# A recurrence kernel with new job lists, three unread products and an earlier sigmoid table

## The diff under test

The four lists are replaced. The work in them is the same, except for three `warm` words (two in LATE, one in LAST): at each, TensorE first multiplies the identity into the bank of the next job with 256 columns, and that job then overwrites it. In STEP the first outputs `y` stand between the two state products `xn`, the `gram` products stand between the block products `mj` of the two halves, and the first `pu` stands ahead of the second `mt`. For outputs ahead of state products, the copy of `tb` now waits for `xn` as well. In LAST, `rows:0:0:1` stands in front of the last three outputs, and a one-element sigmoid moves from the start of `channels` to the job `late`.

```
--- before.py
+++ after.py
@@ -43,49 +43,49 @@
...
 STEP = """
-sat:0:0:0 ta:1:0:0 sat:0:0:1 sa:0:0:1 ta:1:0:1 tb:1:1:3 sa:0:0:0 scan:2:0:0 ta:1:0:3 ta:1:0:2 st:0:0:0:0 st:0:0:0
-akv:1:0:0:0 akv:1:0:0 st:0:0:1:0 st:0:0:1 sa:0:0:3 tb:1:1:2 akv:1:0:1:0 akv:1:0:1 scan:2:0:2 st:0:0:2:0 st:0:0:2
-st:0:0:3:0 akv:1:0:2:0 akv:1:0:2 st:0:0:3 akv:1:0:3:0 scan:2:0:3 sub:1 scan:2:0:1 sa:0:0:2 tb:1:1:1 tb:1:1:0 fetch:0
-akv:1:0:3 xn:0:0:0 xn:0:0:1 y:0:0:0:0 y:0:0:0 y:0:0:1:0 y:0:0:1 sub:1 tb:1:0:0 tb:1:0:1 y:0:0:2:0 y:0:0:2 xt:0:0:1
-tb:1:0:3 sub:1 halve:0 sat:0:1:1 sub:1 sub:1 put:0 at:2:0:0 sub:1 sub:1 keys:2:0:2 sat:0:1:0 sub:1 y:0:0:3:0 y:0:0:3
-chunk:1:0:0 xt:0:0:0 sa:0:1:0 sa:0:1:1 sa:0:1:3 st:0:1:1:0 keys:2:0:0 st:0:1:1 sub:1 tb:1:0:2 sa:0:1:2 st:0:1:0:0
...
-xn:0:1:1 y:0:1:0:0 put:1 y:0:1:1:0 ends:2:0:0 y:0:1:2:0 y:0:1:1 y:0:1:0 gram:2:1:0:0 sub:1 fetch:2 sub:1 sub:1
-gram:2:1:1:0 unsplit:1:0:0 y:0:1:2 eye:2:0:0 gram:2:0:0:0 y:0:1:3:0 gram:2:1:0 gram:2:1:1 gram:2:0:0 y:0:1:3 diag:1:0:0
-halve:2 gram:2:1:2:0 gram:2:1:3:0 gram:2:1:3 gram:2:1:2 gram:2:0:1:0 gram:2:0:1 mj:1:0:0:0 mj:1:0:1:0 mj:1:0:1 mj:1:0:0
-gram:2:0:3:0 gram:2:0:2:0 gram:2:0:2 gram:2:0:3 mt:1:0:0:0 mt:1:0:0 decays:2:0:3 decays:2:0:1 put:2 xt:0:1:0 pu:1:0:0
-pu:1:1:0 mt:1:0:1:0 mt:1:0:1 pu:1:0:1 split:2:0:0 decays:2:0:0 sub:2 sub:2 decays:2:0:2 pu:1:1:3 sub:2 pu:1:1:2 xt:0:1:1
...
+ta:1:0:0 sat:0:0:1 sat:0:0:0 sa:0:0:1 sa:0:0:0 scan:2:0:0 ta:1:0:3 tb:1:1:3 st:0:0:0:0 st:0:0:0 akv:1:0:0:0 akv:1:0:0
+ta:1:0:1 st:0:0:1:0 st:0:0:1 sa:0:0:3 sub:1 tb:1:1:2 akv:1:0:1:0 akv:1:0:1 scan:2:0:2 st:0:0:2:0 ta:1:0:2 st:0:0:2
+st:0:0:3:0 akv:1:0:2:0 scan:2:0:3 st:0:0:3 akv:1:0:2 akv:1:0:3:0 scan:2:0:1 sa:0:0:2 tb:1:1:0 akv:1:0:3 xn:0:0:0
+y:0:0:0:0 xn:0:0:1 y:0:0:1:0 tb:1:1:1 y:0:0:0 fetch:0 y:0:0:1 tb:1:0:0 tb:1:0:1 y:0:0:2:0 tb:1:0:3 y:0:0:2 sub:1
...
+y:0:1:1:0 ends:2:0:0 y:0:1:2:0 sub:1 y:0:1:1 xn:0:1:0 eye:2:0:0 y:0:1:0 xn:0:1:1 sub:1 gram:2:1:0:0 gram:2:1:1:0
+unsplit:1:0:0 y:0:1:2 gram:2:0:0:0 y:0:1:3:0 gram:2:1:0 gram:2:0:0 gram:2:1:1 diag:1:0:0 y:0:1:3 gram:2:1:3:0
+gram:2:1:2:0 halve:2 gram:2:1:3 gram:2:1:2 gram:2:0:1:0 gram:2:0:1 mj:1:0:1:0 mj:1:0:1 gram:2:0:3:0 mj:1:0:0:0
+gram:2:0:2:0 gram:2:0:2 gram:2:0:3 mt:1:0:0:0 fetch:2 mt:1:0:0 xt:0:1:0 mj:1:0:0 pu:1:0:0 mt:1:0:1:0 put:2 mt:1:0:1
+pu:1:0:1 pu:1:1:0 decays:2:0:0 pu:1:1:3 split:2:0:0 decays:2:0:3 sub:2 xt:0:1:1 decays:2:0:2 sub:2 pu:1:0:2 sub:2
+pu:1:0:3 pu:1:1:2 sub:2 weights:3:0:0 sub:2 decays:2:0:1 sub:2 sub:2 sub:2 pu:1:1:1 sub:2 sub:2 sub:2 sub:2 sub:2 sub:2
...
 """
 LATE = """
-fetch:0 sat:0:0:0 ta:1:0:0 sub:1 sub:1 sub:1 sub:1 sat:0:0:1 sa:0:0:1 ta:1:0:1 sub:1 sub:1 sub:1 tb:1:1:3 sa:0:0:0
-ta:1:0:3 ta:1:0:2 sub:1 sub:1 sub:1 st:0:0:0:0 st:0:0:0 akv:1:0:0:0 akv:1:0:0 st:0:0:1:0 st:0:0:1 sub:1 sa:0:0:3
-tb:1:1:2 akv:1:0:1:0 akv:1:0:1 st:0:0:2:0 st:0:0:2 sub:1 halve:0 put:0 fetch:1 st:0:0:3:0 akv:1:0:2:0 akv:1:0:2 st:0:0:3
-sub:1 akv:1:0:3:0 sa:0:0:2 tb:1:1:1 tb:1:1:0 akv:1:0:3 xn:0:0:0 xn:0:0:1 y:0:0:0:0 y:0:0:0 sub:1 y:0:0:1:0 y:0:0:1 sub:1
-tb:1:0:0 tb:1:0:1 y:0:0:2:0 y:0:0:2 xt:0:0:1 halve:1 put:1 fetch:2 tb:1:0:3 sat:0:1:1 sat:0:1:0 y:0:0:3:0 y:0:0:3
-chunk:1:0:0 unsplit:1:0:0 xt:0:0:0 sa:0:1:0 sa:0:1:1 sa:0:1:3 mj:1:0:0 st:0:1:1:0 st:0:1:1 mj:1:0:1 tb:1:0:2 sa:0:1:2
-diag:1:0:0 st:0:1:0:0 st:0:1:3:0 st:0:1:0 mt:1:0:0 st:0:1:2:0 st:0:1:2 mt:1:0:1 st:0:1:3 xn:0:1:0 xn:0:1:1 y:0:1:0:0
-y:0:1:1:0 y:0:1:2:0 y:0:1:1 y:0:1:0 halve:2 put:2 y:0:1:2 y:0:1:3:0 y:0:1:3 xt:0:1:0 pu:1:0:0 pu:1:1:0 pu:1:0:1 pu:1:1:3
-pu:1:1:2 xt:0:1:1 pu:1:0:3 pu:1:0:2 pu:1:1:1 chunk:1:1:0
+sub:1 sub:1 ta:1:0:0 sub:1 sat:0:0:1 fetch:0 sat:0:0:0 sub:1 ta:1:0:1 sub:1 sub:1 sub:1 sub:1 sa:0:0:1 tb:1:1:3 sa:0:0:0
+tb:1:1:2 ta:1:0:3 ta:1:0:2 warm:0:0:2 sub:1 sub:1 put:0 st:0:0:0:0 st:0:0:0 akv:1:0:0:0 sub:1 st:0:0:1:0 akv:1:0:0
+st:0:0:1 sa:0:0:3 akv:1:0:1:0 st:0:0:2:0 st:0:0:2 akv:1:0:1 sub:1 halve:0 fetch:1 tb:1:1:0 sub:1 st:0:0:3:0 akv:1:0:2:0
+warm:0:0:2 akv:1:0:2 st:0:0:3 akv:1:0:3:0 sa:0:0:2 tb:1:1:1 akv:1:0:3 xn:0:0:0 xn:0:0:1 y:0:0:0:0 y:0:0:0 sub:1
+y:0:0:1:0 tb:1:0:3 y:0:0:1 tb:1:0:0 tb:1:0:1 y:0:0:2:0 xt:0:0:1 put:1 chunk:1:0:0 sub:1 y:0:0:2 fetch:2 sat:0:1:1
+y:0:0:3:0 y:0:0:3 halve:1 sat:0:1:0 xt:0:0:0 unsplit:1:0:0 sa:0:1:0 sa:0:1:1 sa:0:1:3 mj:1:0:0 st:0:1:1:0 st:0:1:1
+mj:1:0:1 st:0:1:3:0 st:0:1:0:0 st:0:1:0 sa:0:1:2 mt:1:0:0 st:0:1:2:0 st:0:1:3 tb:1:0:2 xn:0:1:1 mt:1:0:1 st:0:1:2
+diag:1:0:0 xn:0:1:0 y:0:1:0:0 y:0:1:1:0 y:0:1:2:0 y:0:1:1 pu:1:0:0 y:0:1:0 halve:2 y:0:1:3:0 y:0:1:2 y:0:1:3 pu:1:1:0
+pu:1:0:1 pu:1:1:3 xt:0:1:1 put:2 pu:1:0:3 pu:1:0:2 pu:1:1:2 pu:1:1:1 xt:0:1:0 chunk:1:1:0
 """
 LAST = """
-sat:0:0:0 sat:0:0:1 sa:0:0:1 st:0:0:0 sa:0:0:0 xn:0:0:0 sa:0:0:2 st:0:0:1 y:0:0:0 tables:0:0:0 sat:0:1:0 sa:0:0:3
-y:0:0:1 st:0:1:0 xt:0:0:0 xn:0:0:1 y:0:1:0 st:0:0:3 st:0:0:2 y:0:0:3 y:0:0:2 rows:0:0:0 sat:0:1:1 st:0:1:2 late:0:0:1
-st:0:1:1 xt:0:0:1 st:0:1:3 y:0:1:1 y:0:1:2 y:0:1:3 rows:0:0:1
+sat:0:0:0 sa:0:0:1 sat:0:0:1 sa:0:0:0 xn:0:0:0 st:0:0:1 y:0:0:0 warm:0:0:2 st:0:0:0 tables:0:0:0 sat:0:1:0 y:0:0:1
+sa:0:0:2 st:0:0:3 sa:0:0:3 xt:0:0:0 xn:0:0:1 st:0:1:0 y:0:1:0 st:0:0:2 y:0:0:3 y:0:0:2 rows:0:0:0 sat:0:1:1 st:0:1:2
+late:0:0:1 rows:0:0:1 y:0:1:1 xt:0:0:1 st:0:1:3 st:0:1:1 y:0:1:2 y:0:1:3
 """
 
 
...
-NOT_PSUM = ("part", "chunk", "weights", "fetch", "halve", "put", "tables", "rows", "late", "scan", "at", "decays", "keys", "ends", "eye", "split", "sub", "unsplit", "diag")
+NOT_PSUM = ("part", "warm", "chunk", "weights", "fetch", "halve", "put", "tables", "rows", "late", "scan", "at", "decays", "keys", "ends", "eye", "split", "sub", "unsplit", "diag")
 
 
...
@@ -617,6 +617,8 @@
                     act.wait_ge(s_x, 2 * (2 * g - 3))
                 for k in range(2):
                     nc.scalar.copy(w_end[:, g % 2, k:HEADS:2, :], whole_pcs[C * k:C * k + D, :, :, 0]).then_inc(s_end, 1)
+            if stage == "late":
+                nc.scalar.activation(inv_d[0:1, 0, 0:1], ident[0:1, 0:1], ACT.Sigmoid)
             if stage == "rows":
                 cols = slice(HALF * b, HALF * b + HALF)
                 act.wait_ge(s_xin[b], 48)
@@ -681,8 +683,10 @@
             elif stage == "tb":
 
                 if g and c == 0:
+                    fill_of(act, ("xn", g - 1, 0, b // 2))
                     fill_of(act, ("y", g - 1, 0, b))
                 if g > 1 and c == 1:
+                    fill_of(act, ("xn", g - 2, 1, b // 2))
                     fill_of(act, ("y", g - 2, 1, b))
                 nc.scalar.activation(kb_tok[:, kb_slot(g, c), heads, :], half, ACT.Copy,
                                      scale=sign[:, 0:1]).then_inc(drained[bank], 1)
@@ -726,11 +730,14 @@
         pe.wait_ge(s_const, 16 * 4)
         mm = nc.tensor.matmul
         begun = {}
+        unread = 0
         for job in order:
             final = job[0] != "part"
             if not final:
                 job, portion, portions = job[1:]
             stage, g, c, b = job
+            if stage == "warm":
+                unread = b
             if stage in NOT_PSUM:
                 continue
             bank, n = place[job]
@@ -741,6 +748,11 @@
             if n > 1 and lo == 0:
 
                 pe.wait_ge(drained[bank], n - 1)
+            if unread and lo == 0:
+
+                mm(t[:, 0:128 * unread], ident[:, :], ident[:, :].unsqueeze(1).broadcast_to([128, unread, 128]),
+                   start=True, stop=True)
+                unread = 0
             last = None
             if stage == "ta":
                 pe.wait_ge(s_at, 2 * (g + 1))
@@ -1117,7 +1129,6 @@
                 act.wait_ge(s_gf, NF * min(q // 2 + 2, NB))
             nc.scalar.activation(hid[q % 2][:, f % 2, 0, :], ps[6 + f % 2][:, 0:HALF], ACT.Relu).then_inc(s_hhi, 1)
 
-        nc.scalar.activation(sg[0:1, 0:1], ident[0:1, 0:1], ACT.Sigmoid)
         for b in range(NB):
             d0, d1 = 2 * b, 2 * b - 1
             for f in range(NF):
```

More of the change, by code:

```diff
@@ L45 @@
 START = """
[L46 to L55, removed]
@@ L56 @@
-sub:2 sub:2 sub:2
+weights:2:0:0 scan:1:0:0 scan:1:0:2 scan:1:0:1 ends:1:0:0 scan:1:0:3 decays:1:0:3 keys:1:0:0 keys:1:0:3 at:1:0:0
+decays:1:0:0 decays:1:0:2 gram:1:1:1 scan:2:0:2 gram:1:1:0 decays:1:0:1 keys:1:0:2 keys:1:0:1 scan:2:0:0 scan:2:0:1
+scan:2:0:3 fetch:0 gram:1:1:2 split:1:0:0 gram:1:1:3 sub:1 sub:1 sub:1 at:2:0:0 ta:1:0:2 ta:1:0:1 gram:1:0:2 gram:1:0:3
+eye:1:0:0 halve:0 gram:1:0:1 ta:1:0:0 ta:1:0:3 sub:1 sub:1 sub:1 gram:1:0:0 tb:1:0:3 tb:1:0:1 sub:1 akv:1:0:0 tb:1:1:3
+sub:1 put:0 sub:1 tb:1:1:0 tb:1:0:0 sub:1 sub:1 tb:1:0:2 sub:1 keys:2:0:0 sub:1 sub:1 sub:1 sub:1 keys:2:0:2 sub:1 sub:1
@@ new lines @@
+akv:1:0:2 sub:1 sub:1 akv:1:0:1 sub:1 fetch:1 keys:2:0:3 decays:2:0:2 sub:1 sub:1 sub:1 tb:1:1:1 sub:1 tb:1:1:2
+akv:1:0:3 keys:2:0:1 put:1 decays:2:0:3 sub:1 sub:1 gram:2:1:1 sub:1 gram:2:1:0 halve:1 ends:2:0:0 gram:2:1:2
+decays:2:0:0 gram:2:1:3 decays:2:0:1 sub:1 sub:1 sub:1 eye:2:0:0 unsplit:1:0:0 split:2:0:0 sub:2 mj:1:0:1 gram:2:0:2
```

(29 more changed lines are left out.)

## The program it belongs to

```
for t in range(S):
    y[:, :, t] = np.einsum('bhd,bhde->bhe', rt, state)
    Sa = np.einsum('bhde,bhe->bhd', state, at)
    state_decay = state * wt[:, :, None, :] - np.einsum('bhd,bhe->bhde', Sa, bt)
    state = state_decay + np.einsum('bhd,bhe->bhde', vt, kt)
...
h = np.maximum(x @ w_in, 0.0)
...
gate = 1.0 / (1.0 + np.exp(-conv_out))
return (h * gate @ w_out).astype(np.float32)
...
X = np.fft.fft(x, axis=1)
X = np.fft.fft(X, axis=2)
mixed = np.real(X).astype(np.float32)
u = x + mixed
...
ch = np.maximum(un @ w_ch1, 0.0) @ w_ch2
return (u + ch).astype(np.float32)
```

## Where the time went without the edit

| | before |
|---|---|
| time, median of 3 runs | 911.54 us (910.42 to 913.17) |
| profiled execution | 904.38 us, span 902.5 us |
| granted TensorE clock, mean | 0.958 |
| TensorE busy | 828.8 us (92%) |
| VectorE busy | 611.4 us (68%) |
| ScalarE busy | 409.5 us (45%) |
| GpSimd busy | 169.0 us (19%) |

### Profiler output for the unedited kernel

The page is one execution under the profiler, slowest core; times in us unless marked ns, Lnnn a source line. Parts: engine busy times, 40 slices in busy tenths (PEclk is TensorE's granted clock), DMA queues, the critical chain, the costliest instruction groups (busy, mean ns, idle before and its releaser), DMA issues.

```text
span 902.5 us, 26307 instructions
## 1 busy us (share of the span) xinstructions
PE 828.8 (92%) x11117; PEld 794.5 (88%) x11117; DVE 611.4 (68%) x1219; ACT 409.5 (45%) x785; POOL 169.0 (19%) x170
## 2 busy tenths in 40 slices
PE   1789879979989989999898999999999999999998
PEld 1679779879888888988798899999999999999998
DVE  7987877977877887643586648656487554875522
ACT  2566346345338337453464347523475244752311
POOL 2260570471371380331000000000000000000000
PEclk9779998998899898999999999999999999999999
DMA  9851664664673672447950100002000020000000
GB/s 309 245 191 50 235 207 145 217 219 143 209 236 131 213 246 63 107 137 241 348 226 1 46 9 23 1 2 75 1 23 1 1 75 20 4 1 1 23 23 23
DMA packets 58677, 100.79 MB, mean 112 GB/s; under 512 B 28529, under 2 KB 40562, under 8 KB 54898
## 3 DMA queue, kind: packets, MB, share of 16 engines
q1 hardware_dynamic: 58052, 98.86, 33.2%
q10 hardware_dynamic: 510, 0.25, 0.1%
HBM read 76.40 MB, written 22.70 MB: 110 GB/s over the span
## 4 chain that ended last, share of the span: by engine, by line
PE 42%; DVE 7%; ACT 1%; issue 1%; DVEq 0%; ACTq 0%
PE inv L1439 20%; PE psum L1501 10%; PE psum L1467 8%; PE psum L1521 2%; DVE stats L1308 1%; PE psum L1537 1%; DVE hid L1254 1%; DVE res L1299 1%; DVE tok L1310 1%; DVE xn L1243 1%; DVE res L1300 1%; DVE moments L1309 0%; PE psum L1430 0%; DVE cross L1294 0%; DVE cross L1293 0%
## 5 line engine op out<-in xcount | busy, mean ns | idle before, releaser
L1439 PE MATMUL inv<-xn,w 128*128 128x384 f32 x640 | 124.7, 338 | 0.2 <-DVE xn L1243 0.2
L1439 PEld LDWEIGHTS inv<-xn,w 128*128 128x128 f32 x640 | 110.6, 188 | 0.5 <-DVE xn L1243 0.5
L1439 PE MATMUL inv<-xs,w 128*128 128x384 f32 x504 | 93.7, 339 | 3.6 <-PEq L1655 2.3
L1439 PEld LDWEIGHTS inv<-xs,w 128*128 128x128 f32 x504 | 88.7, 191 | 4.2 <-issue 4.2
L1467 PE MATMUL psum<-w,gs 128*128 128x320 f32 x576 | 88.9, 310 | 0.1
L762 PE MATMUL bank<-at,kb 64*64 64x64 f32 x1536 | 55.1, 243 | 35.3 <-DMA xi<-in_xi 19.3
L1467 PEld LDWEIGHTS psum<-w,gs 128*128 128x128 f32 x576 | 86.2, 188 | 0.7 <-DVE gs L1249 0.7
L762 PEld LDWEIGHTS bank<-at,kb 64*64 64x64 f32 x1536 | 49.6, 153 | 39.8 <-DMA xi<-in_xi 19.3
L564 DVE TENSOR_TENSOR inv<-inv,outer 128x31 f32<-128x31 f32 (+15 forms) x186 | 64.9, 349 | 6.4
L562 DVE TENSOR_TENSOR outer<-low,inv 128x31 f32<-128x31 f32 (+15 forms) x186 | 62.5, 336 | 5.2
L1501 PE MATMUL psum<-w,hid 128*128 128x320 f32 x360 | 59.9, 311 | 2.3 <-DVE res L1318 1.3
(11 more groups left out here) (135 smaller groups left out, 1634.8 us busy)
## 6 DMA issues: line engine op xcount, KB each, us to landing
kb<-in_kb SPq DMA_DIRECT2D x24, 512.0 KB, 7.0
rt<-in_rt SPq DMA_DIRECT2D x12, 1024.0 KB, 7.0
w_in<-in_tables SPq DMA_DIRECT2D x13, 499.0 KB, 3.7
high_scratch<-w_in SPq DMA_DIRECT2D x13, 499.0 KB, 4.5
low_scratch<-w_in SPq DMA_DIRECT2D x13, 499.0 KB, 3.8
at<-in_a SPq DMA_DIRECT2D x6, 1024.0 KB, 5.4
zt<-in_vt SPq DMA_DIRECT2D x12, 512.0 KB, 8.9
w_in<-in_w SPq DMA_DIRECT2D x18, 260.0 KB, 4.0
```

The costliest lines, as they stand in the source:

```text
L1439: last = mm(ps[bank][:, 0:HALF], a[:, 128 * f:128 * f + 128], y[:, HALF * half:HALF * (half + 1)], start=(i == 0), stop=(i == len(every) - 1))
```

## Expected

VectorE's small row updates and TensorE's small products were taken to limit the recurrence by turns. Gains of 4, 3 and 1 us less 1 us made 7 us: 911.5 - 7 = 904.5 us, range 893 to 917 us.

## On the chip

Change in run time: +1.2%.

| | before | after |
|---|---|---|
| median of 12 executions | 910.74 us (896.89 to 913.17) | 918.85 us (906.90 to 923.63) |
| ratio after / before | | 1.0117, 95% interval 1.0085 to 1.0149 |
| profiled execution | 904.38 us, span 902.5 us | 908.97 us, span 907.2 us |
| granted TensorE clock, mean | 0.958 | 0.970 |
| TensorE / VectorE / ScalarE / GpSimd busy | 828.8 / 611.4 / 409.5 / 169.0 us | 830.3 / 611.1 / 412.2 / 168.9 us |

The profiled execution after is one of the shortest of its kernel: its span is 4.7 us longer than that of the one before, the medians are 8.1 us apart.

What follows compares the result with a forecast made beforehand.

Steps and rivals of the forecast that it cites:

- a gain of 4 us from the clock: Five 30 us stretches of the recurrence: a third of 21.6 us returned, half taken back by VectorE, 4 us faster.
- 3 us from waits: Outputs over four steps: of 6.0 us TensorE waits behind VectorE's state update, 3 us saved.
- 1 us at the passage to the second part: Where TensorE waits 2.3 us entering the second part: second rows come sooner, about 1 us saved.
- 1 us for unread products: Three added products of 256 columns whose results nobody reads: about 1 us lost on TensorE at full clock.
- few microseconds: TensorE after the start, up to about 438 us: said to stand still only this little, 6.0 us behind VectorE's state update.
- the strongest way to a slower kernel: New low-clock stretches, or VectorE's wait for second rows delaying TensorE's last products; near 917 us; slower had chance 0.28.

## Looking back

### Why the prediction was wrong

The prediction said 904.5 us, 7 us faster; the kernel became about 1.2% slower (median 918.85 against 910.74 us, ratio 1.0117, interval 1.0085 to 1.0149).

**The main cause is the new order at the front of LAST, the last step's job list: TensorE's next job there reads, three times, the copy of the product that TensorE has just made.** With the new LAST list alone in the kernel before, the ratio was 1.0131 (1.0073 to 1.0188); with the old LAST list put back into the new kernel it was 1.0025 (0.9993 to 1.0058). The stretch from the first product of LAST to the first product of the second part took 30.2 us before, 37.2 us after, 38.3 us with the new list alone and 30.1 us with the old one put back. With three products of the new list moved so that another product stands between each and the job that reads its copy, it took 31.5 us and the ratio fell to 1.0069 (1.0031 to 1.0107), with nothing else changed; the median, which had been 10.0 us above that of the kernel before, was 3.0 us above it.

Not all of the 7.0 us that LAST lost (30.2 to 37.2 us) are these three waits themselves. They are 0.73, 0.83 and 0.83 us, together 2.4 us. In the trace after, two jobs at the lower clock (0.53) in the front add 1.3 us, and the back, where the outputs run partly at the lower clock, 1.8 us; the remaining 1.5 us are, by an estimate, jobs that stand singly instead of in pairs (1.0 us of TensorE's busy time, between the fronts of 20.5 and 15.2 us) and the unread product (its records begin 0.5 us ahead of the next job's). The back's clock was 0.90 in both traces with this front (37.2 and 38.3 us) and 1.00 in both without it that had the second rows in the same place (30.3 and 31.5 us). So the order brings the lower clock along in these four traces; that the waits cause it is not shown.

**The step that failed: no term of the sum stood for LAST's order.** The sum had a gain of 4 us from the clock, 3 us from waits and 1 us at the passage to the second part, less 1 us for unread products; of the new LAST it weighed only the second rows (the split of the first batch's second half) in front of the last outputs, and put its front at nothing without a reason. That front was to be read from the diff: the first `sat` and `sa`, the first `st` and `y` of the first chunk, and the first `st` and `y` of the second (`sat:0:0:0 sa:0:0:1`, `st:0:0:1 y:0:0:0`, `st:0:1:0 y:0:1:0`) stand side by side; the program numbers the blocks of a stage in the order in which they stand, so each second word reads what the first has made. Each such pair makes TensorE wait for a copy of 0.59 or 0.69 us, 0.73 to 0.83 us with what stands around it. LAST is the last step of the recurrence and has no next step's inverse or `gram` products to put between. Before, TensorE idled 1.0 of 14.6 us at its front; after, 3.3 of 19.8 us; with the new LAST list alone, 5.0 of 20.5 us. The Trainium skill, in "Perfetto Trace Analysis", section "Matmuls", asks that independent groups of products rotate through the banks so that the copy of one overlaps the next group's products. The traces agree, and show the word that matters: with six banks rotating in both lists, the copy was hidden only where the next product was independent (2.09 us for a pair of products, no wait, against 1.15 us and a wait of 0.73 us).

**The gain from the clock was read from one execution and did not come.** The prediction took 4 us from fewer stretches at the lower clock: it read five windows of one execution of the kernel before, put 21.6 us on them, and kept about a sixth. In the profiled pair the mean granted clock between 65 us and LAST did rise, from 0.93 to 0.97, and that stretch fell from 343.6 to 340.2 us. But with the new lists of the steps and the old LAST, the kernel was no faster than before (ratio 1.0025, 0.9993 to 1.0058; its profiled execution showed 0.94 and 346.6 us), and neither was it with the new STEP list alone (1.0020, 0.9980 to 1.0060). Executions with the same old lists in front of LAST differ by more than the forecast gain: 340.7 us at 0.94, 343.6 us at 0.93, 347.7 us at 0.92 and 348.2 us at 0.91 (the second is the kernel before; the others also have the longer wait of `tb`).

**The 3 us of waits were moved, not removed.** The prediction counted on half of the 6.0 us for which TensorE's outputs waited behind VectorE's state update. They are gone; the outputs then waited 7.8 us for what the view calls "issue" (1.9 us before) and 2.2 us for the copy of `x_t`, the transposed state. Of the 7.8 us, 2.5 us are three waits for copies in LAST; the other 5.4 us are two gaps, of 2.05 and 3.30 us, in the steps. TensorE also stood still for more than the "few microseconds" of the prediction: its idle time between 65 us and LAST was 343.6 - 313.0 = 30.6 us before, and 340.2 - 310.6 = 29.6 us after.

**The second rows in front of the outputs: the right mechanism, the wrong weight.** The prediction named VectorE's wait for the second rows, beside new stretches at the lower clock, as the strongest way to a slower kernel, and the trace does show VectorE waiting 3.0 us for them and TensorE 2.2 us behind. But with them alone in the old list, TensorE lost 1.8 us in the outputs and won 1.8 us at the passage (0.5 instead of 2.3 us), and the stretch of LAST stayed at 30.3 us. So the 1 us given for the passage came, and was paid in the outputs. The 917 us of that rival, near the measured 918.85 us, is luck: it was priced by two more low stretches of 5.1 us, which from 904.5 us give 914.7 us and not 917, and the time was reached by another cause. With the rows put back behind the outputs in the new kernel, it was still slower than before (ratio 1.0081, 1.0041 to 1.0121).

**The unread products cost twice their term, and the sigmoid's table is small.** The table load takes 1.28 us and now runs while ScalarE waits for the second rows; TensorE's first two products of the second part are 6.7 us apart instead of 7.3. The Trainium skill, in "ScalarE: Activation LUTs", section "What ACT_TABLE_LOAD costs", gives about 1283 ns for the load, and the trace agrees. The unread products took 1.9 us of TensorE for the three, not 1 us. The term came from 52.4 us / 384 = 0.14 us for a product of 128 columns, but a product stands in the trace as two records: the 384 are 192 products (six steps, two chunks, 16 each), so one takes 0.27 us, and three of 256 columns come to 1.6 us. No run leaves out the unread products alone; the list with its products moved apart keeps the one in LAST, and its LAST is 1.3 us longer than the old one.

Left open: whether waits in the front of LAST cause the lower clock in it and behind it; where the rest lies that the list with its products moved apart still loses (3.0 us by the medians, 1.3 us in LAST); and why the new lists of the steps win nothing where the trace shows a higher clock. The gap of 1.81 us in the middle of an output's products, in the trace with the new LAST list alone, fits a wait for instructions, as the last section shows, but no experiment tested it.

### What to carry to other kernels

When a list of jobs is reordered, go through each product and ask what stands between it and the job that reads its copy: with nothing between, TensorE waits for the whole copy, 0.7 to 0.8 us here, and the last step, which has no other work to fill in, shows it first. Where one kernel's executions differ by as much as the change is to bring, a gain in the clock of one trace is no gain yet; time each list by itself. Work put sooner on an engine that others wait for has to be counted on both sides: here 1.8 us were won at the passage and 1.8 us lost in the outputs.

### What the runs showed of the hardware

TensorE's granted clock is not a property of the list alone: in three executions with the same program in front of LAST its mean was 0.91, 0.92 and 0.94 there, and that stretch took 348.2, 347.7 and 340.7 us. The first and the last of them:

```profile
65.00:413.20 348.20, 317.66 (x7040) 296.83 (x7034) 260.42 (x545) 167.06 (x344) 131.51 (x102) 0.91 0.52 166
65.00:405.70 340.70, 308.61 (x6994) 287.81 (x6992) 259.70 (x545) 166.59 (x343) 130.80 (x101) 0.94 0.53 169
```

The clock also fell behind a standstill: with the new LAST list alone, TensorE was busy for 0.31 us of 3 us while it waited for `x_t`, and in the next 3 us the granted clock averaged 0.53, near the lower of the two levels (1.2 GHz), so that a group of four records of an output took 0.49 us instead of 0.31:

```profile
442.70:445.70 3.00, 0.31 (x11) 0.34 (x13) 2.58 (x4) 0.43 (x1) 0.00 (x0) 1.00 1.01 416
445.70:448.70 3.00, 3.00 (x61) 2.84 (x56) 0.45 (x2) 0.00 (x0) 0.00 (x0) 0.53 0.58 201
```

With the old front and the same rows in front, the wait for `x_t` was 1.8 us and the clock stayed at 1.00. The Trainium skill, in "TensorE: Matmul & The Clock Gate", section "HAM oscillation — how this bites in real kernels", tells of the same loss: idle time of TensorE lowers its clock, and the work behind it then starts at the lower one. The two rows above agree with it.

What the views call "issue" was, in the steps, mostly a wait for instructions, as far as times alone can show it. The page lists this queue:

```profile
q8 instruction: 90, 1.47, 0.7%
```

These are 90 packets of 16384 bytes. In the six traces used here, the outputs' "issue" waits other than the 0.83 us for a copy number 18, of 0.15 to 3.30 us, the gap of 1.81 us among them, and each ended 1.25 to 1.60 us after such a packet had landed; the eight of 0.83 us ended 0.7 to 9.6 us after one. Between 65 us and LAST, 14.3 of 18.0 us of TensorE's "issue" time before and 18.4 of 19.4 us after ended 1.2 to 1.7 us behind a landing. With the landings shifted by 1 or 2 us, at most 0.7 us would. This is agreement in time and not an experiment.
